# Two gated layers on one core: tile gates by tanh ahead of step 0, the first product by halves, TensorE occupied while it waits, and the first tile's waits and places reordered

## Chip, cores and metric

One core of one Trainium2 chip. The metric is the device time in microseconds (us) of one execution, the median of several runs. Times within an execution are from a hardware profile, counted from the start of its span.

## What is computed

A sequence of 6,080 tokens with 256 channels goes through a gated recurrence and two feed-forward layers of width 2,048. Cut to what matters:

```python
sig = 1.0 / (1.0 + np.exp(-f_logit))
f = lower_bound + (1.0 - lower_bound) * sig
h = f[:, t] * h + (1 - f[:, t]) * x[:, t]            # over t, the recurrence
# layer 1
h = x @ w_in
P = a[0] + a[1]*h + a[2]*h*h + a[3]*h*h*h
Q = 1.0 + abs(b[0])*abs(h) + abs(b[1])*h*h
x = (P / (Q + 1e-06)) @ w_out
# layer 2
r = np.maximum(x @ w_in2, 0.0)
out = (r * r) @ w_out2
```

## The kernel before

Channels lie on partitions (two halves k of 128), tokens run along the free axis in 12 tiles, the first (HEAD) of 448, the rest of 512. Each tile goes through 8 steps; a step covers two of the 16 chunks of 128 hidden channels. Step n belongs to tile n // 8. Every fp32 product is made of three fp32r matmuls, from operands split into a rounded part (`hi`) and the rest (`lo`), so a group "up" or "down" of one step is 12 matmuls. `up1` and `down1` are layer 1's products, `up2` and `down2` layer 2's. In step n TensorE does `up1(n)`, `down2(n-12)`, `down1(n-2)` and `up2(n-10)`; up to step 8 only `up1(n)` and `down1(n-3)`. The order on each engine is written out by hand, each engine runs its queue in order, and semaphores join them.

For one step of layer 1, ScalarE (ACT) makes a linear part and an absolute value from the product in PSUM (`linear_parts`, L347 to L353), later |q|, its logarithm and the exponential of the negative, which is 1/Q (`reciprocal`, L355 to L363). VectorE (DVE) makes the numerator (`numerator`, three operations, L448 to L451) and then for the step before it `quotient` (L453 to L469): `g_hi` (L458), the product back with Q (L460) and the rest (L464 in tile 0, L467 after). `g_lo` is made by GpSimd (POOL) in tile 0 (L543) and by VectorE after (L469). POOL also makes layer 2's `g_lo` (L550).

Ahead of each tile its gates are made: exponential and add on ScalarE (`exp_gate`, L302 and L304), four part reciprocals on VectorE (`reciprocal_part`, L417), an affine on ScalarE (`affine_gate`, L309), then on VectorE per half k the product with x and the scan (`scan`, L423 and L427), x rounded on ScalarE (L314, for tile 0 by halves L375), its rest on VectorE (L436, for tile 0 L491). Tile t+1's gates are spread over the steps of tile t.

The weights arrive in 16 pieces of 512 KB, in the order of their use; piece 0, 1, 3 and 5 are w_in of layer 1, piece 2, 4, 6 and 7 its w_out, 8 to 15 layer 2's. A piece is rounded on ScalarE (`round_piece`, L334) and its rest made on VectorE (pieces 1 to 5, before step 0, L497) or on POOL (`lo_piece`, L527). Loads are issued by the SyncE (SP) queue, three by ScalarE's (the second half of tile 0's gates and pieces 0 and 1). The product of layer 1 alternates between the PSUM tensors h1 and h2 in steps 0 to 7 (`h1_of`), then uses h1 alone, as h2 is layer 2's. The waits of which the text speaks:

```python
def h1_of(n):
    return h2 if n < STEPS and n % 2 else h1
...
need(pe, num_done, n - 1 if n <= STEPS else n)      # up1(n)
...
need(act, rest_done, n - 1)                          # ahead of step n's absolute value
...
pool.wait_ge(abs_done, n + 1)                        # POOL, step n
if n - 2 < STEPS:
    need(pool, rest_done, n - 1)
```

## Time and profile before

| | |
|---|---|
| median of 3 runs | 1124.93 us (1122.35 to 1128.16) |
| the profiled execution | 1124.51 us, its span 1122.7 us |
| TensorE (PE) busy | 1060.4 us, 94% of the span |
| VectorE (DVE) busy | 977.5 us, 87% |
| ScalarE (ACT) busy | 886.5 us, 79% |
| POOL busy | 246.4 us, 22% |
| mean granted TensorE clock | 0.983 of full |

Busy shares are means over the whole span. PEld in the rows is TensorE's loading of weights, which overlaps its matmuls. PEclk is the granted clock of TensorE as a share of full: 1.00 is 2.4 GHz, a matmul at 0.5 runs at 1.2 GHz. A name in `<-` reads output from inputs, with buffer numbers left out; `[3.58 <-DVE p_sb L451]` is idle time of the engine ahead of the instruction and what ended it.

### The profile page before, as it was taken

How to read it: one execution, taken by the hardware profiler on the slowest of the kernel's cores; microseconds unless marked ns; L12 is line 12 of the kernel's file. 1: busy time of each engine (PE TensorE's matmuls, PEld its weight loads, DVE VectorE, ACT ScalarE, POOL GpSimd, SP SyncE). 2: the span in 40 equal slices, each digit the busy share in tenths (PEclk: the TensorE clock that was granted, in tenths of full speed). 3: DMA queues.
4: the chain of work that ended last, by engine and by line, in shares of the span. 5: the costliest groups of instructions: out<-in, count | busy, mean ns of one | idle time of the engine just before them, and what ended most of it. 6: DMA issues, size and time to landing. Idle time of an engine off the chain costs nothing.

```text
span 1122.7 us, 12086 instructions
## 1 busy us (share of the span) xinstructions
PE 1060.4 (94%) x4608; PEld 876.0 (78%) x4608; DVE 977.5 (87%) x818; ACT 886.5 (79%) x894; POOL 246.4 (22%) x108
## 2 busy tenths in 40 slices
PE   3756999999999999999999999999999999999998
PEld 2545787888888888888888888888888888888876
...
DMA packets 16600, 27.83 MB, mean 25 GB/s; under 512 B 1184, under 2 KB 6048, under 8 KB 16544
## 3 DMA queue, kind: packets, MB, share of 16 engines
...
q10 hardware_dynamic: 688, 1.28, 0.3%
...
## 4 chain that ended last, share of the span: by engine, by line
PE 70%; DVE 19%; issue 5%; ACT 5%; DMA 0%; DVEq 0%; ACTq 0%
PE h L216 36%; PE y L216 35%; DVE p_sb L451 3%; DVE lin_sb L448 3%; DVE g_hi L458 3%; DVE gate_sb L417 2%; DVE q_sb L460 2%; DVE p_sb L467 2%; DVE g_lo L469 2%; ACT q_sb L353 1%; ACT lin_sb L351 1%; ACT relu_sb L341 1%; DVE x_lo L441 1%; ACT relu_sb L345 1%; DVE relu_sb L464 0%
## 5 line engine op out<-in xcount | busy, mean ns | idle before, releaser
L550 POOL TENSOR_TENSOR g_lo<-relu_sb,g_hi 128x1024 fp32r<-128x1024 f32 (+1 forms) x85 | 203.4, 2393 | 717.1 <-ACT q_sb L353 697.7
L216 PE MATMUL h<-x_hi,win_hi 128*128 128x512 f32 (+1 forms) x768 | 302.5, 394 | 35.6 <-DVE x_lo L491 16.5
L216 PE MATMUL y<-g_hi,wout_hi 128*128 128x512 f32 (+1 forms) x768 | 302.6, 394 | 23.6 <-POOL g_lo L543 14.3
L216 PE MATMUL h<-x_lo,win_hi 128*128 128x512 f32 (+1 forms) x768 | 300.7, 392 | 0.0
L216 PE MATMUL y<-g_hi,wout_lo 128*128 128x512 f32 (+1 forms) x768 | 300.7, 391 | 0.0
L216 PE MATMUL y<-g_lo,wout_hi 128*128 128x512 f32 (+1 forms) x768 | 300.6, 391 | 0.0
L216 PE MATMUL h<-x_hi,win_lo 128*128 128x512 f32 (+1 forms) x768 | 300.2, 391 | 0.0
L341 ACT ACTIVATE relu_sb<-h 128x1024 f32<-128x1024 f32 (+1 forms) x96 | 97.8, 1019 | 166.2 <-PE h L216 151.9
L216 PEld LDWEIGHTS h<-x_hi,win_hi 128*128 128x128 f32 x768 | 146.7, 191 | 67.4 <-issue 21.7
L216 PEld LDWEIGHTS y<-g_hi,wout_hi 128*128 128x128 f32 x768 | 146.0, 190 | 60.5 <-issue 16.4
L448 DVE TENSOR_TENSOR lin_sb<-lin_sb,h 128x1024 f32<-128x1024 f32 (+1 forms) x96 | 115.8, 1206 | 77.0 <-ACT q_sb L353 76.9
L216 PEld LDWEIGHTS h<-x_lo,win_hi 128*128 128x128 f32 x768 | 146.8, 191 | 28.9
L216 PEld LDWEIGHTS h<-x_hi,win_lo 128*128 128x128 f32 x768 | 146.6, 191 | 29.1
L216 PEld LDWEIGHTS y<-g_hi,wout_lo 128*128 128x128 f32 x768 | 146.2, 190 | 28.7
L216 PEld LDWEIGHTS y<-g_lo,wout_hi 128*128 128x128 f32 x768 | 146.3, 191 | 28.4
L351 ACT ACTIVATE lin_sb<-h,coef 128x1024 f32<-128x1024 f32 (+1 forms) x96 | 113.6, 1183 | 14.7 <-PE h L216 10.5
L458 DVE SCALAR_TENSOR_TENSOR g_hi<-p_sb,coef,r_sb 128x1024 fp32r<-128x1024 f32 (+1 forms) x96 | 124.9, 1302 | 0.0
L451 DVE SCALAR_TENSOR_TENSOR p_sb<-lin_sb,coef,h 128x1024 f32<-128x1024 f32 (+1 forms) x96 | 121.3, 1264 | 0.0
L449 DVE SCALAR_TENSOR_TENSOR q_sb<-q_sb,coef,h 128x1024 f32<-128x1024 f32 (+1 forms) x96 | 121.2, 1263 | 0.0
L460 DVE SCALAR_TENSOR_TENSOR q_sb<-q_sb,g_hi 128x1024 f32<-128x1024 f32 (+1 forms) x96 | 116.5, 1214 | 3.3
L467 DVE SCALAR_TENSOR_TENSOR p_sb<-p_sb,coef,q_sb 128x1024 f32<-128x1024 f32 x88 | 113.1, 1285 | 3.1
L353 ACT ACTIVATE q_sb<-h,coef 128x1024 f32<-128x1024 f32 (+1 forms) x96 | 105.0, 1094 | 13.4 <-DVE relu_sb L464 12.7
...
## 6 DMA issues: line engine op xcount, KB each, us to landing
...
hid_sb<-x_dram SPq DMA_DIRECT2D x11, 512.0 KB, 3.7
out_dram<-y_sb SPq DMA_DIRECT2D x10, 512.0 KB, 2.8
wout_raw<-moe_w_out_dram SPq DMA_DIRECT2D x8, 512.0 KB, 10.3
win_raw<-moe_w_in_dram SPq DMA_DIRECT2D x6, 512.0 KB, 9.3
win_raw<-moe_w_in_dram ACTq DMA_DIRECT2D x2, 512.0 KB, 6.9
...
hid_sb<-x_dram SPq DMA_DIRECT2D x1, 448.0 KB, 7.1
```

The lines of the kernel that those rows point to most:

```text
L216: last = nc.tensor.matmul(dst, w[wi], m[mi], start=start and i == 0, stop=stop and i == 2)
L341: act.activation(relu, h2[:, :, 0:tok], ACT.Relu).then_inc(relu_done, 1)
L351: act.activation(lin_sb[:, :, 0:wide(n)], h, ACT.Identity, scale=a_coef[3], bias=a_coef[2]).then_inc(lin_done, 1)
L353: act.activation(q_sb[:, n % 2, :, 0:wide(n)], h, ACT.Abs, scale=b1).then_inc(abs_done, 1)
L417: nc.vector.reciprocal(part, part).then_inc(gate_recip, 1)
L448: nc.vector.tensor_tensor(lin, lin, h, ALU.mult).then_inc(cubic_done, 1)
L449: nc.vector.scalar_tensor_tensor(out=q, in0=q, scalar=b0_abs, in1=h, op0=ALU.add, op1=ALU.mult).then_inc(signed_done, 1)
L451: nc.vector.scalar_tensor_tensor(out=p, in0=lin, scalar=a_coef[1], in1=h, op0=ALU.add, op1=ALU.mult).then_inc(num_done, 1)
L458: nc.vector.scalar_tensor_tensor(out=hi, in0=p, scalar=a_coef[0], in1=r, op0=ALU.add, op1=ALU.mult).then_inc(g1hi_done, 1)
L460: nc.vector.scalar_tensor_tensor(out=q, in0=q, scalar=Q_ONE, in1=hi.bitcast(F32), op0=ALU.add, op1=ALU.mult).then_inc(back_done, 1)
L467: nc.vector.scalar_tensor_tensor(out=p, in0=p, scalar=a_coef[0], in1=q, op0=ALU.add, op1=ALU.subtract).then_inc(rest_done, 1)
L550: nc.gpsimd.tensor_tensor(lo, act2, hi.bitcast(F32), ALU.subtract).then_inc(g2lo_done, 1)
```

## The change

- Tiles 0, 1 and 2 take their gates as tanh: sigmoid(z) = 0.5 + 0.5 tanh(z/2), so f = (lb/2 + 1/2) + (1/2 - lb/2) tanh(z/2). Exponential, add and reciprocals go for these tiles; tile 0's logits lie in a tensor of its own (`gate_first`), tile 2's in `y_sb`, so all three are loaded and put through tanh ahead of step 0. From tile 3 on the gates are as before. The kernel starts with the table set `exp_and_others` and loads `natural_log_exp_and_others` behind step 0's absolute value.
- x of tile 0 comes in two transfers; the two halves of x join the first product as each is ready (`up1_first`), x's second half is rounded behind piece 1 on ScalarE. Piece 1 moves from ScalarE's to SP's queue, and the gate logits of tiles 1 and 2 are issued ahead of piece 2.
- TensorE does ten matmuls of 512 columns, whose results are not used, as soon as piece 0 is rounded.
- In tile 0 the order on ScalarE becomes |q|, linear part, logarithm, absolute value, exponential; the absolute value of step n waits for the product with Q (`back_done`) of quotient n-2, which now goes to `relu_sb` and no longer overwrites q, and not for its rest.
- Pieces: ScalarE rounds 3 to 7 among steps 0 to 6 (`ROUND_AT`); VectorE rounds and splits piece 2 alone; POOL makes the rest of pieces 1 and 3 to 7, the latter in steps 0, 2, 3, 5 and 7 (`SPLIT_AT`).
- h1 and h2 alternate in steps 8 and 9 too; the first product of layer 2 waits for numerator 9 instead of 7.

```diff
+EARLY_GATES = 3
+
+AHEAD = 10
...
+        with nc.sbuf_tensor("gate_first", [P, KD, TOK], F32) as gate_first:
+            pass
...
-            return h2 if n < STEPS and n % 2 else h1
+            return h2 if n < STEPS + 2 and n % 2 else h1
...
+        def gate_of(t, k):
+
+            return (gate_first if t == 0 else y_sb if t == 2 else gate_sb)[:, k, 0:width(t)]
...
-        EARLY = range(1, 6)
+        AHEAD_PIECE = 2
...
+        SPLIT_AT = {0: (3,), 2: (4,), 3: (5,), 5: (6,), 7: (7,), **{n: (n,) for n in range(STEPS, len(pieces))}}
+        ROUND_AT = {0: (3,), 1: (4,), 2: (5,), 4: (6,), 6: (7,), **{n - 1: (n,) for n in range(STEPS, len(pieces))}}
...
-            load_f(0, 0)
+            gate_in(sp, 0, 0)
             sp.dma_start(coef[:, 0:8], coefs).then_inc(coef_in, 16)
-            load_x(0)
+            x0_in(sp, 0)
+            x0_in(sp, 1)
+            load_piece(sp, 1)
+            for t in (1, 2):
+                for k in range(KD):
+                    gate_in(sp, t, k)
             for c in range(2, len(pieces) // 2):
                 load_piece(sp, c)
-            for k in range(KD):
-                load_f(1, k)
             load_x(1)
             for c in range(len(pieces) // 2, len(pieces)):
...
+            def up1_first():
+
+                weight_wait(0, 0)
+                for k in range(KD):
+                    pe.wait_ge(x1lo_first[k], 1)
+                    for c in range(GC):
+                        last = three(h1[:, c, 0:HEAD], [z[:, k, c * P:(c + 1) * P] for z in win[0][:2]],
+                                     [z[:, k, 0:HEAD] for z in x1], k == 0, k == KD - 1)
+                last.then_inc(up1_done, 1)
...
-                    pe.wait_ge(x1lo_ready, t + 1)
-                need(pe, num_done, n - 1 if n <= STEPS else n)
+                    pe.wait_ge(x1lo_ready, t)
+                need(pe, num_done, n - 1 if n <= STEPS + 2 else n)
...
-                    pe.wait_ge(num_done, STEPS)
+                    pe.wait_ge(num_done, STEPS + 2)
...
+            pe.wait_ge(w_hi, 1)
+            for _ in range(AHEAD):
+                nc.tensor.matmul(y2[:, 0, :], win[0][0][:, 0, 0:P], win[0][0][:, 0, 0:TOK], start=True, stop=True)
...
-            act.preload_act_table_set("natural_log_exp_and_others")
+            act.preload_act_table_set("exp_and_others")
             gate_in(act, 0, 1)
-            for c in range(2):
-                load_piece(act, c)
+            load_piece(act, 0)
+
+            def tanh_gate(t, k):
+                act.wait_ge((f0_loaded, f_loaded, f2_loaded)[t][k], 16)
+                g = gate_of(t, k)
+                act.activation(g, g, ACT.Tanh, scale=0.5).then_inc(gate_tanh, 1)
...
+
+                if t < EARLY_GATES:
+                    act.wait_ge(gate_tanh, KD * t + k + 1)
+                    scale, bias = lb_half, lb_mid
+                else:
...
+
+                need(act, back_done if n - 2 < STEPS else rest_done, n - 1)
+                act.activation(q_sb[:, n % 2, :, 0:wide(n)], h1_of(n)[:, :, 0:wide(n)], ACT.Abs, scale=b1).then_inc(abs_done, 1)
...
             for k in range(KD):
-                exp_gate(0, k)
-            round_piece(0)
+                tanh_gate(0, k)
             act.wait_ge(coef_ready, 1)
             for k in range(KD):
                 affine_gate(0, k)
-                if k == 0:
-                    round_piece(1)
+            round_piece(0)
             for k in range(KD):
                 act.wait_ge(scanned, k + 1)
                 act.activation(x1[0][:, k, 0:HEAD], hid_sb[:, k, 0:HEAD], ACT.Copy).then_inc(x1hi_first[k], 1)
-            for c in range(2, EARLY.stop + 1):
-                round_piece(c)
+                if k == 0:
+                    round_piece(1)
+            for t in (1, 2):
+                for k in range(KD):
+                    tanh_gate(t, k)
...
-                if layer1(n):
-                    linear_parts(n)
+                if n == 1:
+                    absolute(n)
+                    linear(n)
+                    reciprocal(n - 1)
+                elif 0 < n < STEPS:
+                    positive(n - 1)
+                    linear(n)
+                    logarithm(n - 1)
+                    absolute(n)
+                    power(n - 1)
+                elif layer1(n):
+                    linear(n)
+                    absolute(n)
+                if n == 0:
+                    act.preload_act_table_set("natural_log_exp_and_others")
                 if s == 7 and t + 1 < TILES:
                     x1_round(t + 1)
-                if layer1(n - 1) and n < GROUPS:
+                if STEPS <= n < GROUPS:
                     reciprocal(n - 1)
-                if n == 0 or STEPS <= n + 1 < len(pieces):
-                    round_piece(n + 1 if n else STEPS - 1)
-                if n == 0:
-                    exp_gate(1, 0)
-                if s == 1 and t + 1 < TILES:
+                for c in ROUND_AT.get(n, ()):
+                    round_piece(c)
+                if s == 1 and EARLY_GATES <= t + 1 < TILES:
                     exp_gate(t + 1, 1)
                 if s == 3 and 0 <= t - 2 < TILES - 1:
...
+                if n < STEPS:
+                    rest = relu_sb[:, :, 0:HEAD]
+                    need(dve, g1lo_first, n)
+                    nc.vector.scalar_tensor_tensor(out=rest, in0=q, scalar=Q_ONE, in1=hi.bitcast(F32), op0=ALU.add, op1=ALU.mult).then_inc(back_done, 1)
+                    dve.wait_ge(back_done, n + 1)
+                    nc.vector.scalar_tensor_tensor(out=rest, in0=p, scalar=a_coef[0], in1=rest, op0=ALU.add, op1=ALU.subtract).then_inc(rest_done, 1)
+                    return
...
-                    need(dve, g1lo_first, n)
-                    nc.vector.scalar_tensor_tensor(out=relu_sb[:, :, 0:HEAD], in0=p, scalar=a_coef[0], in1=q,
-                                                   op0=ALU.add, op1=ALU.subtract).then_inc(rest_done, 1)
...
             for k in range(KD):
                 dve.wait_ge(x1hi_first[k], 1)
-                last = nc.vector.tensor_tensor(x1[1][:, k, 0:HEAD], hid_sb[:, k, 0:HEAD], x1[0][:, k, 0:HEAD].bitcast(F32), ALU.subtract)
-            last.then_inc(x1lo_ready, 1)
+                nc.vector.tensor_tensor(x1[1][:, k, 0:HEAD], hid_sb[:, k, 0:HEAD], x1[0][:, k, 0:HEAD].bitcast(F32), ALU.subtract).then_inc(x1lo_first[k], 1)
             keep_state(0)
-            for c in EARLY:
-                hi, lo, raw = piece_of(c)[1]
-                dve.wait_ge(w_hi, c + 1)
-                nc.vector.tensor_tensor(lo, raw, hi.bitcast(F32), ALU.subtract).then_inc(w_lo_early, 1)
+            hi, lo, raw = piece_of(AHEAD_PIECE)[1]
+            dve.wait_ge(w_loaded[AHEAD_PIECE], 16)
+            nc.vector.tensor_copy(hi, raw).then_inc(w_hi_dve, 1)
+            dve.wait_ge(w_hi_dve, 1)
+            nc.vector.tensor_tensor(lo, raw, hi.bitcast(F32), ALU.subtract).then_inc(w_lo_dve, 1)
...
-                    if s in (0, 1, 3, 4):
+                    if s in (0, 1, 3, 4) and t + 1 >= EARLY_GATES:
                         reciprocal_part(t + 1, (0, 1, 3, 4).index(s))
...
-                pool.wait_ge(w_hi, c + 1)
+                pool.wait_ge(w_hi, c + 1 if c < AHEAD_PIECE else c)
...
+            pool.wait_ge(x1lo_first[KD - 1], 1)
+            lo_piece(1)
...
-                if n < 2:
-                    lo_piece(EARLY.stop + n)
-                elif STEPS <= n < len(pieces):
-                    lo_piece(n)
+                for c in SPLIT_AT.get(n, ()):
+                    lo_piece(c)
```

How it moves instructions, first on ScalarE around the absolute value of step 3 of tile 0. `h1`/`h2` hold the product, `lin_sb` is the linear part, `q_sb<-h` the absolute value, `q_sb<-q_sb` is |q|, `r_sb` logarithm and exponential. Before:

```order
L351 ACTIVATE lin_sb<-h2,coef 128x2x448 [waits num_done,up1_done]
L353 ACTIVATE q_sb<-h2,coef 128x2x448 [waits rest_done]
L358 ACTIVATE q_sb<-q_sb 128x2x448 [waits signed_done]
L361 ACTIVATE r_sb<-q_sb,coef 128x2x448 [waits g1lo_first,q_done]
L363 ACTIVATE r_sb<-r_sb 128x2x448 [waits ln_done]
```

Now, from the rounding of piece 5 in step 2:

```order
L388 ACTIVATE win1_hi<-win1_raw 128x2x512 [waits w_loaded5]
L415 ACTIVATE q_sb<-q_sb 128x2x448 [waits signed_done]
L404 ACTIVATE lin_sb<-h2,coef 128x2x448 [waits num_done,up1_done]
L421 ACTIVATE r_sb<-q_sb,coef 128x2x448 [waits g1lo_first,q_done]
L410 ACTIVATE q_sb<-h2,coef 128x2x448 [waits back_done,up1_done]
L426 ACTIVATE r_sb<-r_sb 128x2x448 [waits ln_done]
```

The absolute value moved behind |q|, linear part and logarithm, and waits for `back_done` in place of `rest_done`.

The second place is POOL in tile 0, whose `g1_lo` TensorE waits for, and whose pieces stand between. Before:

```order
L527 TENSOR_TENSOR win1_lo<-win1_raw,win1_hi 128x2x512 [waits w_hi]
L527 TENSOR_TENSOR wout1_lo<-wout1_raw,wout1_hi 128x1024 [waits w_hi,abs_done] x2
L543 TENSOR_TENSOR g1_lo<-relu_sb,r_sb 128x2x448 [waits rest_done,abs_done] x4
L543 TENSOR_TENSOR g1_lo<-relu_sb,r_sb 128x2x448 [waits scanned,rest_done,abs_done] x2
```

Now:

```order
L608 TENSOR_TENSOR win1_lo<-win1_raw,win1_hi 128x2x512 [waits w_hi]
L608 TENSOR_TENSOR win1_lo<-win1_raw,win1_hi 128x2x512 [waits w_hi,x1lo_first1]
L608 TENSOR_TENSOR win1_lo<-win1_raw,win1_hi 128x2x512 [waits w_hi,abs_done]
L627 TENSOR_TENSOR g1_lo<-relu_sb,r_sb 128x2x448 [waits rest_done,abs_done]
L608 TENSOR_TENSOR wout1_lo<-wout1_raw,wout1_hi 128x1024 [waits w_hi]
L627 TENSOR_TENSOR g1_lo<-relu_sb,r_sb 128x2x448 [waits rest_done,abs_done]
L608 TENSOR_TENSOR win1_lo<-win1_raw,win1_hi 128x2x512 [waits w_hi]
L627 TENSOR_TENSOR g1_lo<-relu_sb,r_sb 128x2x448 [waits rest_done,abs_done] x2
L608 TENSOR_TENSOR wout1_lo<-wout1_raw,wout1_hi 128x1024 [waits w_hi]
L627 TENSOR_TENSOR g1_lo<-relu_sb,r_sb 128x2x448 [waits scanned,rest_done,abs_done] x2
```

Four of the pieces that VectorE or POOL took ahead of step 2 now follow a `g1_lo` directly.

## Rows read from the trace of the kernel before

**Rows 1.** The page: busy time, share of the span and instructions of each engine.

```profile
PE 1060.4 (94%) x4608; PEld 876.0 (78%) x4608; DVE 977.5 (87%) x818; ACT 886.5 (79%) x894; POOL 246.4 (22%) x108
```

**Rows 2.** Windows: stretch, length, each engine's busy us (instructions), granted clock, DMA share, GB/s.

```profile
31.00:81.60 50.60, 31.64 (x120) 26.90 (x120) 48.97 (x46) 33.66 (x37) 12.60 (x6) 0.83 0.06 18
81.60:111.10 29.50, 20.92 (x72) 16.86 (x72) 24.51 (x21) 18.98 (x21) 9.36 (x5) 0.82 0.07 18
111.10:172.30 61.20, 57.15 (x253) 48.19 (x253) 56.96 (x46) 51.85 (x54) 24.41 (x11) 0.97 0.03 9
172.30:1100.00 927.70, 920.86 (x4048) 760.04 (x4049) 818.98 (x678) 750.65 (x750) 192.72 (x80) 1.00 0.05 16
```

**Rows 3.** The chain of waits up to 125 us: start, us, what.

```profile
7.36 2.44 DVE gate_sb L417 x2
...
16.51 4.43 PE h L216 x12
...
23.07 1.09 DVE lin_sb L448
...
99.11 1.22 DVE lin_sb L448
...
111.13 4.36 PE y L216 x12
115.48 2.69 PE h L216 x12
```

**Rows 4.** Timeline of the start: start, us, engine, line, operation, out<-in.

```profile
0.73 1.28 ACT L294 ACT_TABLE_LOAD   x1 [0.73 <-PEq L565]
...
4.56 0.58 ACT L302 ACTIVATE gate_sb<-gate_sb 128x448 f32<-128x448 f32 x1 [2.55 <-DMA gate_sb<-f_logit_dram]
...
11.64 0.56 DVE L423 SCALAR_TENSOR_TENSOR hid_sb<-gate_sb,hid_sb 128x448 f32<-128x448 f32 x1
```

**Rows 5.** DMA issues at 1.64, 1.7 and 2.62 us: KB, us to landing.

```profile
hid_sb<-x_dram SPq DMA_DIRECT2D x1, 448.0 KB, 7.1
...
win_raw<-moe_w_in_dram ACTq DMA_DIRECT2D x1, 512.0 KB, 8.1
...
win_raw<-moe_w_in_dram SPq DMA_DIRECT2D x1, 512.0 KB, 9.8
```

**Rows 6.** Timeline of DVE and ACT in steps 3 and 4.

```profile
44.28 1.09 DVE L448 TENSOR_TENSOR lin_sb<-lin_sb,h 128x896 f32<-128x896 f32 x1 [1.14 <-ACT q_sb L353]
...
50.78 1.75 DVE L417 RECIPROCAL gate_sb<-gate_sb 128x256 f32<-128x256 f32 x1
50.89 1.01 ACT L353 ACTIVATE q_sb<-h,coef 128x896 f32<-128x896 f32 x1 [2.21 <-DVE relu_sb L464]
...
52.44 1.03 DVE L448 TENSOR_TENSOR lin_sb<-lin_sb,h 128x896 f32<-128x896 f32 x1
```

**Rows 7.** Timeline of DVE and POOL at 81, 91 and 169 us.

```profile
81.50 1.15 DVE L458 SCALAR_TENSOR_TENSOR g_hi<-p_sb,coef,r_sb 128x896 fp32r<-128x896 f32 x1
...
90.68 2.36 POOL L527 TENSOR_TENSOR win_lo<-win_raw,win_hi 128x1024 fp32r<-128x1024 f32 x1
90.98 1.27 DVE L451 SCALAR_TENSOR_TENSOR p_sb<-lin_sb,coef,h 128x1024 f32<-128x1024 f32 x1
...
92.17 1.82 DVE L458 SCALAR_TENSOR_TENSOR g_hi<-p_sb,coef,r_sb 128x896 fp32r<-128x896 f32 x1
...
168.75 2.38 POOL L527 TENSOR_TENSOR wout_lo<-wout_raw,wout_hi 128x1024 fp32r<-128x1024 f32 x1
...
169.85 2.37 DVE L436 TENSOR_TENSOR x_lo<-hid_sb,x_hi 128x1024 fp32r<-128x1024 f32 x1
```

**Rows 8.** Timeline of PE in the first product and at step 9.

```profile
17.39 0.57 PE L216 MATMUL h<-x_hi,win_lo 128*128 128x448 f32 x1
17.76 0.57 PE L216 MATMUL h<-x_hi,win_hi 128*128 128x448 f32 x1
...
92.31 0.80 PE L216 MATMUL h<-x_hi,win_hi 128*128 128x512 f32 x1 [3.58 <-DVE p_sb L451]
```

More of the change, by code:

```diff
@@ L406, in _ @@
                     affine_gate(t + 1, 1)
-                if s == 7 and t + 2 < TILES:
+                if s == 7 and EARLY_GATES <= t + 2 < TILES:
                     exp_gate(t + 2, 0)
@@ L476, in g2_rest @@
                 nc.vector.tensor_tensor(lo, act2, hi.bitcast(F32), ALU.subtract).then_inc(g2lo_last, 1)
-            for i in range(4):
-                reciprocal_part(0, i)
-                if i == 0:
-                    dve.wait_ge(coef_in, 16)
-                    nc.vector.tensor_scalar(lb_one, lb, -1.0, 1.0, ALU.mult, ALU.add)
-                    nc.vector.memset(carry, 0.0).then_inc(carried, 1)
-                    nc.vector.memset(q_one, Q_ONE)
-                    nc.vector.scalar_tensor_tensor(out=b0_abs, in0=b0_abs, scalar=-1.0, in1=b0_abs, op0=ALU.mult, op1=ALU.max).then_inc(coef_ready, 1)
+            nc.vector.memset(carry, 0.0).then_inc(carried, 1)
+            nc.vector.memset(q_one, Q_ONE)
+            dve.wait_ge(coef_in, 16)
+            nc.vector.tensor_scalar(lb_one, lb, -1.0, 1.0, ALU.mult, ALU.add)
+            nc.vector.tensor_scalar(lb_half, lb, -0.5, 0.5, ALU.mult, ALU.add)
+            nc.vector.tensor_scalar(lb_mid, lb, 0.5, 0.5, ALU.mult, ALU.add)
+            nc.vector.scalar_tensor_tensor(out=b0_abs, in0=b0_abs, scalar=-1.0, in1=b0_abs, op0=ALU.mult, op1=ALU.max).then_inc(coef_ready, 1)
             dve.wait_ge(coef_ready, 1)
```

81 lines of the change are left out of this document (48 added, 33 removed).

## Prediction, made before the result was known

> **What bounds the kernel now.** I read the page first, then the windows, then the chain of waits, then the timeline of each engine up to 180 us. On the page TensorE (PE) is busy for 94% of the span [rows 1], but that is a mean over unlike stages, and the windows part them [rows 2]. From 172.3 to 1100 us it is busy 920.86 of 927.7 us at the full clock: nothing done elsewhere can shorten that stretch, it can only start earlier. From 31 to 81.6 us it is busy 31.64 of 50.6 us, at a mean granted clock of 0.83, while VectorE (DVE) is busy 48.97 us. From 81.6 to 111.1 us it idles 8.6 us, and from 111.1 to 172.3 us only 4.05 us. So the edit is worth what it takes from the time until TensorE is fed without gaps, and every microsecond gained there stays.
>
> The chain says what that time hangs on [rows 3]: reciprocals of tile 0's gates, the first product at 16.51 us, and the numerator of step 0 at 23.07 us. From there to step 9 (99.11 us) ten numerators follow one another on VectorE. The step period shows in [rows 6]: numerator of step 3 at 44.28, of step 4 at 52.44. The 8.16 us hold six VectorE operations, one reciprocal of 1.75, and 1.1 us in which VectorE waits for ScalarE's absolute value, which itself sat 2.21 us waiting for the last operation of the quotient (rest_done).
>
> **The sum, part by part.** I call S(n) the start of step n's numerator on VectorE. Before: S(0) 23.07, S(9) 99.11.
>
> 1. *Tanh for tile 0.* Gone from the path: two exponentials with their adds and four reciprocals. Tanh starts where the exponential did, at 4.56, and I give it the same 0.58 [rows 4]. The second one ends near 5.6, the affine behind it by 6.5. The recurrence then waits for x: its first half, now 224 KB, lands between the midpoint of before's x transfer, (4.56 + 8.74)/2 = 6.6 (at 4.56 the gate half ahead of it had landed [rows 4]), and its end, 1.64 + 7.1 = 8.74 [rows 5]; I take 7.0. It was 11.64 [rows 4]. Piece 1 has as many KB in front of it as before (1,920 with itself), so it lands at 1.7 + 8.1 = 9.8 again [rows 5]; its rounding (1.05) is now queued on ScalarE ahead of x_hi's second half and makes that 0.35 us late. Both halves are ready at 7.0 + 4.87 + 0.35 = 12.2, against 16.51.
>
> 2. *TensorE kept busy.* Its ten matmuls start after the rounding of piece 0, at 8.2. Low-clock spacing is 17.76 - 17.39 = 0.37 us for 448 columns [rows 8], so 0.42 for 512: ten take 4.3 and end at 12.5. They delay the first product by 0.3 and bring the clock forward. That product took 4.43 us [rows 3]; at the higher clock a group of twelve takes 2.5 (2.69 with its last matmul's tail [rows 3]). I take 2.7, bounds 2.5 and 4.5. It ends at 15.2, was 20.94: **5.7 us**. Products by halves cost nothing: the same twelve matmuls, and the halves are hidden behind the ten.
>
> 3. *Steps 0 to 2.* S(0) = 15.2 + 2.15 = 17.35. The four tanh of tiles 1 and 2 lie ahead of it on ScalarE, 11.1 to 13.4; the last needs 2,944 KB landed, as many as piece 3 before, which landed at 2.62 + 9.8 = 12.4 [rows 5]. They are hidden, with 1.8 us to spare. The second table load (1.28 in [rows 4]) and the rounding of piece 3 run beside the numerator of step 0; S(1) = 17.35 + 3.2 + 1.25 = 21.8 with no slack. The Trainium skill, ScalarE: Activation LUTs, section What ACT_TABLE_LOAD costs, adds a drain of about 1.38 us to each switch; by that S(1) would be 1.1 us later and the whole 1112.8. I keep 1.28, the row. Step 2 waits for ScalarE, which has nine operations of about 1 us between 20.6 and 29.3: S(2) = 29.4. Piece 2's rounding and rest on VectorE (2 x 1.2 at most) end by 16.1 and are hidden.
>
> 4. *Absolute value ahead of the rest (back_done), no reciprocals.* VectorE's period falls to its six operations, 3.05 + 3.4 = 6.45 us. With the two scans of tile 1 steps 5 and 6 carry 1.92 more each; before, the scan covered the wait for ScalarE, so those two steps gain little.
>
> 5. *Against it: four pieces moved from VectorE to POOL.* POOL's part in steps 2, 3, 5 and 7 becomes g_lo (2.09) plus a piece (2.36), 4.45 us from about S(n), while the numerator lasts 3.05. The next VectorE operation reads two SBUF operands. [Rows 7] shows what that costs: g_hi takes 1.15 with POOL quiet, but 1.82 when it starts while POOL still works on a piece, and x_lo 2.37; each ends 0.95 to 1.1 after POOL. The numerator's operations, with one operand in PSUM, do not stretch (1.27 beside POOL). So g_hi ends at S + 5.5 instead of S + 4.3: **1.2 us** in each of the four steps, 4.8 in all. The Trainium skill, SBUF — State Buffer, section Who interferes with whom, calls this an exclusive lock, the second to issue blocked until the first finishes. By that rule the whole operation comes behind POOL, which adds 0.2 at each place, 1 us in the sum; I go by the row. Bounds: 0 and 1.4 a step.
>
>    S(3) = 29.4 + 7.65 = 37.05, S(4) = 44.7, S(5) = 51.2, S(6) = 51.2 + 6.45 + 1.2 + 1.9 = 60.75, S(7) = 69.1. Numerator 7 ends at 72.15, POOL at 69.1 + 0.15 + 4.45 = 73.7, x_lo at 74.8: tile 1's first product starts at 75.0, was 81.64. **6.6 us**, little more than after the first product: the step gains and the collisions nearly cancel, the wait of step 2 included.
>
> 6. *h1/h2 alternate for two steps more.* The product of step 8 takes 4.65 as before, so S(8) = 88.65 - 6.6 = 82.05. Step 9's product no longer waits for the numerator of step 8: the wait of 3.58 before 92.31 [rows 8] goes. Late next is the absolute value of step 9, behind quotient 7, whose g_hi waits for POOL's piece 8 (until 86.5, ends 87.5; back 88.65): S(9) = 89.8, was 99.11: **9.3 us**. Quotient 8 with its wait for piece 9 (5.9) and x_lo of y (1.0), and no reciprocal of 1.75 between them: TensorE's next product starts at 89.8 + 3.55 + 5.9 + 1.0 + 0.1 = 100.35, was 111.13 [rows 3]: **10.8 us**.
>
> 7. *From there to 172 us.* Two more reciprocals (3.5) leave VectorE and two exponentials with adds leave ScalarE; TensorE's idle 4.05 us is the ceiling, nothing the floor, since a group of matmuls may now wait for quotient 9. I take 2.0, the middle: TensorE's share of the work there is fixed. **12.8 us** in all.
>
> The profiled execution took 1124.51 us (span 1122.7, 1.8 around it), 0.4 below the median of 1124.93. 1124.5 - 12.8 = **1111.7**.
>
> **Rivals.**
> *A. POOL's pieces cost VectorE nothing.* If POOL's pieces finish in time, item 5 is not paid: 12.8 + 4.8 = 17.6, so 1107. For it: the pieces of steps 8 to 10 collided before too, so nothing new is paid there. Against: up to 172 us five operations of this kind start while POOL works, and all five stretch, as the two in [rows 7]. 0.15.
> *B. The start is queued.* ScalarE takes its queue in order, and x_hi, tanh and the table load now stand behind landings. If piece 1 lands as late as 12.4 (2.6 more) and the switch costs 1.1 more: 12.8 - 3.7 = 9.1, so 1115.4. 0.13.
> *C. Given back in tile 1.* TensorE falls to the lower clock at each new wait, as after the 3.58 in [rows 8] (a matmul of 0.80) and in the stretch at 0.82 [rows 2]. Two or three groups more at that clock, 2 us each, and item 7 at its floor: 12.8 - 2 - 6 = 5, so 1119.7. 0.04.
> *D. Slower: the ten matmuls and the shorter gaps never bring the clock up.* Place: from the first product to that of step 16 (172.3 before), 40 groups of twelve matmuls. At the lower clock 26 groups of 448 columns at 4.45 and 14 of 512 at 5.1 take 187 us; from 12.5 that ends at 200, 27 us later than before, so 1152. It decides once some three quarters of those matmuls run low: 102 us at the full clock, 187 at the lower, and 165 are there until 178. Against: the mean clock there was 0.82 to 0.97 with longer gaps [rows 2]. 0.02.
> That the change does not do what it says cannot be seen in a wait removed on the path: the reciprocals are gone from the program. What can fail is the clock at the first product, and that is the upper bound of item 2.
>
> **How the numbers follow.** Forecast 0.66, A 0.15, B 0.13, C 0.04, D 0.02. The forecast's own bounds: x half at 8.7 (+1.7), the clock at the first product (+1.8), POOL 0 to 1.4 a step, item 7 0 to 4.05. They rarely add, so 1107 to 1117; with A's low side and B the range is 1105.5 to 1118.0, which leaves C, D and the tails outside. A measurement of this kernel can tell about 0.5% (5.6 us) from no change. Faster by more, under 1119.3: forecast, A, B and a part of C, 0.93; within: 0.05; slower: 0.02.
>
> **What would show it.** Right: first real matmul between 12 and 13 us and its group under 3.5; S(1) near 22, S(2) near 29.5; g_hi of 2.2 to 2.4 us in steps 2, 3, 5, 7 and of 1.15 in 4 and 6; the product of step 8 at 75, of step 16 near 159.5; the stretch behind it unchanged. Wrong: matmul spacing of 0.37 through tile 0, a table load with a pause of over a microsecond behind it, x_hi's second half waiting for piece 1, or TensorE idling over 5 us between steps 10 and 16.

## The result and the profile after

The changed kernel takes 1116.36 us (median of 4 runs, 1115.52 to 1117.29), the kernel before 1124.75 in its 4 runs beside it (1122.35 to 1128.16). The ratio is 0.992, with a 95% interval from 0.990 to 0.9941: 8.4 us less, where 12.8 were forecast. The profiled execution took 1116.45 us with a span of 1114.7.

The windows of the changed kernel come first, cut where the program's places now lie: up to 75.0 us tile 0, up to 100.3 the first steps of tile 1, up to 159.5 the rest of tile 1. Columns as in [rows 2].

```profile
12.50:20.00 7.50, 5.19 (x24) 4.43 (x24) 7.10 (x8) 6.58 (x10) 2.85 (x1) 1.00 1.08 364
20.00:75.00 55.00, 34.99 (x132) 29.30 (x132) 52.24 (x46) 41.07 (x44) 24.14 (x11) 0.81 0.25 85
75.00:100.30 25.30, 19.04 (x69) 16.06 (x70) 20.84 (x18) 13.29 (x13) 9.18 (x5) 0.75 0.07 21
100.30:159.50 59.20, 56.03 (x257) 47.53 (x255) 55.01 (x44) 52.12 (x53) 23.67 (x11) 1.00 0.03 9
159.50:1090.00 930.50, 921.03 (x4041) 759.65 (x4041) 820.38 (x679) 752.52 (x753) 194.03 (x81) 1.00 0.05 16
```

In tile 0 VectorE is now busy 52.24 of 55.0 us, so it is what bounds there, and TensorE's mean clock is no better than before (0.81, against 0.83 in [rows 2]). In the last window TensorE idles 9.5 us of 930.5.

The timeline of the changed kernel's start, columns as in [rows 4]:

```profile
7.24 0.63 DVE L503 SCALAR_TENSOR_TENSOR hid_sb<-gate_first,hid_sb 128x448 f32<-128x448 f32 x1 [2.31 <-DMA hid_sb<-x_dram]
7.69 2.40 POOL L608 TENSOR_TENSOR win_lo<-win_raw,win_hi 128x1024 fp32r<-128x1024 f32 x1 [7.25 <-ACT win_hi L388]
7.91 3.14 DVE L507 TENSOR_TENSOR_SCAN hid_sb<-gate_first,coef,hid_sb 128x448 f32<-128x448 f32 x1
...
11.60 1.15 DVE L507 TENSOR_TENSOR_SCAN hid_sb<-gate_first,coef,hid_sb 128x448 f32<-128x448 f32 x1
...
13.41 0.44 PE L242 MATMUL h<-x_hi,win_hi 128*128 128x448 f32 x1 [1.11 <-DVE x_lo L572]
...
17.16 1.00 ACT L410 ACTIVATE q_sb<-h,coef 128x896 f32<-128x896 f32 x1
18.18 1.28 ACT L472 ACT_TABLE_LOAD   x1
19.47 1.06 ACT L388 ACTIVATE win_hi<-win_raw 128x1024 fp32r<-128x1024 f32 x1
...
22.69 1.09 DVE L528 TENSOR_TENSOR lin_sb<-lin_sb,h 128x896 f32<-128x896 f32 x1 [1.23 <-ACT lin_sb L404]
```

Two scans of the same shape: 3.14 us the first, 1.15 the second. The first one starts 0.2 us behind GpSimd's rest of piece 0 and ends 1.0 behind that one's end (10.09). The table load takes 1.28, and ScalarE's next operation starts 1.29 after it began: there is no pause behind it.

Then three places further on, from the timeline of the changed kernel: step 2's quotient, the first product of tile 1, and that of tile 2 (step 16).

```profile
32.34 2.39 POOL L608 TENSOR_TENSOR wout_lo<-wout_raw,wout_hi 128x1024 fp32r<-128x1024 f32 x1
33.38 2.30 DVE L538 SCALAR_TENSOR_TENSOR g_hi<-p_sb,coef,r_sb 128x896 fp32r<-128x896 f32 x1
...
72.87 2.34 POOL L608 TENSOR_TENSOR wout_lo<-wout_raw,wout_hi 128x1024 fp32r<-128x1024 f32 x1
73.66 2.63 DVE L516 TENSOR_TENSOR x_lo<-hid_sb,x_hi 128x1024 fp32r<-128x1024 f32 x1
76.35 0.79 PE L242 MATMUL h<-x_hi,win_hi 128*128 128x512 f32 x1 [6.87 <-DVE x_lo L516]
...
158.41 2.39 POOL L608 TENSOR_TENSOR wout_lo<-wout_raw,wout_hi 128x1024 fp32r<-128x1024 f32 x1
159.51 2.37 DVE L516 TENSOR_TENSOR x_lo<-hid_sb,x_hi 128x1024 fp32r<-128x1024 f32 x1
161.94 0.50 PE L242 MATMUL h<-x_hi,win_hi 128*128 128x512 f32 x1 [2.26 <-DVE x_lo L516]
162.27 0.40 PE L242 MATMUL h<-x_lo,win_hi 128*128 128x512 f32 x1
...
163.03 0.63 PE L242 MATMUL h<-x_lo,win_hi 128*128 128x512 f32 x1
```

Each time the VectorE operation that starts beside a piece of GpSimd's ends about a microsecond after it. The last three rows show something else: 1.1 us into step 16's product the matmuls' recorded times go from 0.40 to 0.63 us, the low clock, and the product, twelve matmuls, takes 4.6 us. Before, the same product stood behind the same gap (2.25 us) and went on at 0.39 and took 3.0:

```profile
172.28 0.50 PE L216 MATMUL h<-x_hi,win_hi 128*128 128x512 f32 x1 [2.25 <-DVE x_lo L436]
...
173.52 0.39 PE L216 MATMUL h<-x_hi,win_lo 128*128 128x512 f32 x1
```

This is where the gain stood at each place:

| place | before, us | after, us | gained | forecast |
|---|---|---|---|---|
| first product starts | 16.51 | 13.41 | 3.1 | 4.0 |
| S(0) | 23.07 | 18.26 | 4.8 | 5.7 |
| S(3), S(4) | 44.28, 52.44 | 38.01, 45.88 | 6.3, 6.6 | 7.2, 7.7 |
| tile 1's first product (step 8) | 81.64 | 76.35 | 5.3 | 6.6 |
| S(9) | 99.11 | 91.72 | 7.4 | 9.3 |
| first y product of tile 1 | 111.13 | 102.16 | 9.0 | 10.8 |
| tile 2's first product (step 16) | 172.28 | 161.94 | 10.3 | 12.8 |
| second scan of the next tile | 241.20 | 232.86 | 8.3 | 12.8 |

Behind the last line the distance stays (943.26 against 934.90 for the scan of a late tile: 8.4; the two spans differ by 8.0). So 0.9 us is missing from the first scan on, 1.3 at step 8, 1.8 at the y product, 2.5 at step 16, and 2.0 more are lost behind it, in a stretch that the forecast called unchanged.

### The profile page after: what moved, and what is told of

It is laid out like the page before. It is cut to its first block, busy times and chain, and to the rows that moved or that the text cites. A ratio compares the mean times of both kernels' runs of the same rounds, so it can differ in the third digit from the quotient of the medians.

```text
span 1114.7 us, 12185 instructions
## 1 busy us (share of the span) xinstructions
PE 1061.4 (95%) x4618; PEld 876.4 (79%) x4618; DVE 966.8 (87%) x805; ACT 881.9 (79%) x888; POOL 256.5 (23%) x112
## 4 chain that ended last, share of the span: by engine, by line
PE 72%; DVE 16%; issue 6%; ACT 5%; DMA 0%; POOL 0%; SPq 0%; DVEq 0%; ACTq 0%; POOLq 0%
PE h L242 36%; PE y L242 36%; DVE g_hi L538 3%; DVE lin_sb L528 2%; DVE p_sb L531 2%; DVE p_sb L549 2%; DVE q_sb L547 2%; DVE gate_sb L497 1%; ACT q_sb L410 1%; DVE g_lo L551 1%; ACT lin_sb L404 1%; ACT relu_sb L395 1%; DVE x_lo L521 1%; ACT relu_sb L399 1%; DVE relu_sb L543 1%
## 5 line engine op out<-in xcount | busy, mean ns | idle before, releaser
L538 DVE SCALAR_TENSOR_TENSOR g_hi<-p_sb,coef,r_sb 128x1024 fp32r<-128x1024 f32 (+1 forms) x96 | 130.3, 1358 | 0.0
L421 ACT ACTIVATE r_sb<-q_sb,coef 128x1024 f32<-128x1024 f32 (+1 forms) x96 | 109.8, 1144 | 2.9
L551 DVE TENSOR_TENSOR g_lo<-p_sb,r_sb 128x1024 fp32r<-128x1024 f32 x88 | 107.8, 1225 | 3.1
```

The source lines that it names most:

```text
L421: act.activation(r, q, ACT.Ln, bias=q_one).then_inc(ln_done, 1)
L538: nc.vector.scalar_tensor_tensor(out=hi, in0=p, scalar=a_coef[0], in1=r, op0=ALU.add, op1=ALU.mult).then_inc(g1hi_done, 1)
L551: nc.vector.tensor_tensor(lo, p, r, ALU.mult).then_inc(g1lo_done, 1)
```

## The experiments

My theory after this reading: (a) the 0.9 at the start and 1.1 at each x_lo come from a VectorE operation with two operands in SBUF running into a piece of GpSimd's; (b) the 2 us behind step 16 are the clock. Against (a): the DMA traffic of the start slows the scan, or the pieces cost the same wherever they are done. Against (b): the later tiles wait for something that the change made late. The other runs undo one part of the change each, to price it; none undoes the tanh of tiles 0 and 1, so that part has no price of its own. Ratios are against the kernel before, run on the same chip; spans are those of the profiled executions. "In the median" is a difference of medians of two jobs, in which the kernel before itself differed by up to 0.7 us (1124.75 to 1125.45), so less than about 1 us is not told apart.

**The start: piece 0's rest on VectorE.**

```diff
             for k in range(KD):
                 scan(0, k)
+            hi, lo, raw = piece_of(0)[1]
+            dve.wait_ge(w_hi, 1)
+            nc.vector.tensor_tensor(lo, raw, hi.bitcast(F32), ALU.subtract).then_inc(w_lo_first, 1)
...
-            lo_piece(0)
-
             pool.wait_ge(x1lo_first[KD - 1], 1)
```

The waits for the rests are renumbered to match, here and in the runs with pieces on VectorE below.

> Theory: tile 0's first scan took 3.14 us instead of 1.15 because POOL was working on the rest of piece 0 (7.69 to 10.09 us) and the scan reads two SBUF operands. With that rest made by VectorE behind the two scans (1.2 us) and POOL quiet, the first scan takes 1.15 again, the first real matmul starts near 12.8 (13.41 in the changed kernel) and all behind it 0.5 to 0.7 us earlier: about 1115.7 against 1116.4. Rival: the scan is long because transfers of x and weights land at that time; then it stays at 3.1, VectorE does 1.2 us more ahead of the first product, and the time rises to about 1117.5.

1115.54 us, ratio 0.9924 (0.9912 to 0.9936). The timeline of its start:

```profile
7.80 1.15 DVE L507 TENSOR_TENSOR_SCAN hid_sb<-gate_first,coef,hid_sb 128x448 f32<-128x448 f32 x1
...
10.57 1.20 DVE L572 TENSOR_TENSOR win_lo<-win_raw,win_hi 128x1024 fp32r<-128x1024 f32 x1
...
12.45 0.44 PE L242 MATMUL h<-x_hi,win_hi 128*128 128x448 f32 x1 [0.60 <-DVE x_lo L575]
```

The scan is back at 1.15 with the same transfers running, so it was GpSimd and not the DMA. The first matmul starts at 12.45 and S(0) is 17.30, what the forecast had (12.5 and 17.35). At step 16 the kernel is 1.5 us ahead of the changed one (160.47), and its product takes 4.6, low clock again. In the profiled executions 1.8 us of span are left of it (1112.9); the medians differ by 0.8, with intervals that overlap, so the time alone would not show it.

**No matmuls ahead of the first product**; it leaves out the ten whose result is not used.

```diff
-AHEAD = 10
+AHEAD = 0
```

> The ten matmuls ahead of the first product are left out; their results are not used, so the output is the same. Theory: the first products then start at the same 13.4 but run at the lower clock for their first microseconds, as before (twelve in 4.4 us), so the product of step 0 ends 1.5 to 2.0 us later and the step 0 numerator starts at 20 instead of 18.26; 1118.1. Rival: the lower clock is hidden, because what follows waits for ScalarE and VectorE anyway (four tanh, the table load): numerator 1 within 0.5 us of 22.69 and 1116.4 unchanged.

1119.32 us, ratio 0.9952 (0.9938 to 0.9965). The first two matmuls of its first product, from the timeline:

```profile
13.70 0.71 PE L242 MATMUL h<-x_hi,win_hi 128*128 128x448 f32 x1 [13.70 <-DVE x_lo L572]
14.21 0.57 PE L242 MATMUL h<-x_lo,win_hi 128*128 128x448 f32 x1
```

A matmul is recorded at 0.57 here and at 0.37 in the changed kernel; the first 24 end at 21.29 instead of 18.60, and S(0) is 20.66 instead of 18.26. The ten matmuls are worth 2.4 us at S(0), 2.8 at step 16 (164.74) and 3.0 in the median, more than the 1.7 expected.

**The first product whole**, behind both halves of x.

```diff
                 for k in range(KD):
                     pe.wait_ge(x1lo_first[k], 1)
+                for k in range(KD):
                     for c in range(GC):
...
```

> The first product waits for both halves of x before its first matmul. Theory (as I forecast): halves are worth nothing by themselves, but since the second half came late (14.01 against 13.3 for the first), the first matmul starts at 14.1 instead of 13.41 and step 0's numerator 0.7 us later: 1117.1. Rival: the matmuls hidden behind the wait leave numerator 1 where it was, 22.69: 1116.4.

1119.09 us, ratio 0.9946 (0.9934 to 0.9958). The timeline of its first product:

```profile
14.18 0.44 PE L242 MATMUL h<-x_hi,win_hi 128*128 128x448 f32 x1 [2.05 <-DVE x_lo L573]
14.46 0.37 PE L242 MATMUL h<-x_lo,win_hi 128*128 128x448 f32 x1
...
15.34 0.58 PE L242 MATMUL h<-x_hi,win_lo 128*128 128x448 f32 x1
```

The gap behind the ten matmuls is 2.05 instead of 1.11 us, the clock falls 1.2 us into the product, and S(0) is 20.29: 2.0 later, 2.7 in the median. The forecast gave the halves no worth of their own, and this run's expectation (1117.1, rival 1116.4) missed too: it had the later start, 0.8, but not the clock. That the halves matter because they keep the gap short is the likely reading, not a shown one: the same product stayed up behind a gap of 1.74 us in the run with pieces 4 to 7 on VectorE, and was low behind 1.07 in the run with the reciprocal alone, below.

**Pieces 4 to 7 on VectorE**, in the same steps behind the quotient.

```diff
+                if n in DVE_SPLIT_AT:
+                    hi, lo, raw = piece_of(DVE_SPLIT_AT[n])[1]
+                    dve.wait_ge(w_hi, DVE_SPLIT_AT[n])
+                    nc.vector.tensor_tensor(lo, raw, hi.bitcast(F32), ALU.subtract).then_inc(w_lo_step, 1)
```

`DVE_SPLIT_AT` is `{2: 4, 3: 5, 5: 6, 7: 7}`, and GpSimd's `SPLIT_AT` loses these four.

> The rest of pieces 4 to 7 is made by VectorE (1.2 us each) in the same steps 2, 3, 5, 7, POOL does only g_lo there. Theory: on POOL each piece costs VectorE 1.2 us of waiting (g_hi 2.3 to 2.4 instead of 1.15), on VectorE it costs 1.13 of work, so g_hi takes 1.15 everywhere and the time stays within 1 us: 1115 to 1117; the product of step 8 starts earlier by about 1.4 since x_lo no longer waits for POOL. Rival: POOL's help is worth its full length, the long g_hi has another cause; then VectorE has 4.5 us more and the time rises to about 1120.

1115.29 us, ratio 0.9922 (0.9909 to 0.9936). Its step 2, from the timeline:

```profile
33.37 1.15 DVE L542 SCALAR_TENSOR_TENSOR g_hi<-p_sb,coef,r_sb 128x896 fp32r<-128x896 f32 x1
...
36.75 1.22 DVE L597 TENSOR_TENSOR wout_lo<-wout_raw,wout_hi 128x1024 fp32r<-128x1024 f32 x1
36.98 2.98 POOL L635 TENSOR_TENSOR g_lo<-relu_sb,r_sb 128x896 fp32r<-128x896 f32 x1 [4.60 <-DVE relu_sb L549]
37.88 1.08 DVE L532 TENSOR_TENSOR lin_sb<-lin_sb,h 128x896 f32<-128x896 f32 x1
```

g_hi is back at 1.15 (2.30 in the changed kernel), and the piece costs VectorE 1.13 of its own: S(3) is 37.88 instead of 38.01, S(7) 70.46 instead of 70.57. GpSimd's help with these pieces is worth nothing (1.1 us less in the median without it, with intervals that overlap). What the run gains is at the x_lo of tile 1 (1.22 instead of 2.63): step 8's product starts at 74.82, 1.5 earlier. The collision works the other way too: GpSimd's g_lo takes 2.98 here beside VectorE's piece, against 2.10 in the changed kernel's step 2.

**The absolute value waits for the rest again.**

```diff
-                need(act, back_done if n - 2 < STEPS else rest_done, n - 1)
+                need(act, rest_done, n - 1)
```

> The absolute value waits for the rest again (rest_done), the order on ScalarE stays. Theory: VectorE then waits 1.0 to 1.1 us for ScalarE in the steps without a scan (3, 4, 5), and in step 2 not, since ScalarE is late there anyway; numerator 7 starts about 3.3 us later (73.9 for 70.57), 1119.5. Rival: TensorE or POOL set the pace of tile 0, nothing moves: 1116.4.

1121.46 us (12 runs, 1119.12 to 1125.16), ratio 0.9976 (0.9964 to 0.9988). Its step 4, from the timeline:

```profile
47.21 1.01 ACT L410 ACTIVATE q_sb<-h,coef 128x896 f32<-128x896 f32 x1 [2.44 <-DVE relu_sb L545]
48.32 1.09 DVE L528 TENSOR_TENSOR lin_sb<-lin_sb,h 128x896 f32<-128x896 f32 x1 [1.21 <-ACT q_sb L410]
```

The old wait is back (1.14 in [rows 6]). The kernel is late by 1.4 us at S(3), 2.4 at S(4), 3.6 at S(5), 3.5 at step 8's product (79.82), 4.2 at S(9) and 6.6 at step 16's product (168.53). Of the 6.6, 1.6 are the clock: a product at 117.30 takes 4.6 us behind a gap of 2.01, where in the changed kernel it takes 3.0 (112.31) behind 1.96. Near the end it is the other way round: behind a gap of 2.03 us a product stays up here (1076.9) and falls in the changed kernel (1070.18). 5.1 us are left in the median, more than the 3.1 expected. Of the parts that a run undid it is the largest.

**h1 and h2 alternate in tile 0 only**, as before, with the waits on the numerator that belong to it.

```diff
-            return h2 if n < STEPS + 2 and n % 2 else h1
+            return h2 if n < STEPS and n % 2 else h1
```

> h1 and h2 alternate up to step 7 only, as before; all else as in the changed kernel. Theory: step 9's product waits again for numerator 8 (ends 87.4): it starts near 87.5 instead of 83.75 and takes over 4 us after a gap of 3.6, so numerator 9 starts at about 94.5 instead of 91.72; 2.5 to 3 us slower, 1119. Rival: numerator 9 hangs on quotient 7 and POOL's piece 8 alone, and the alternation is worth less than 1 us: 1117.

1115.58 us, ratio 0.9917 (0.9903 to 0.993). The wait of 3.58 us returns and the places are late by some 2.3 us: S(9) 94.19 instead of 91.72, the y product 104.59 instead of 102.16, step 16 164.15 instead of 161.94. Yet the end isn't late. The timeline of its step 16 tells why:

```profile
164.15 0.51 PE L242 MATMUL h<-x_hi,win_hi 128*128 128x512 f32 x1 [2.27 <-DVE x_lo L516]
...
165.19 0.40 PE L242 MATMUL h<-x_lo,win_hi 128*128 128x512 f32 x1
```

The gap is the same as in the changed kernel (2.27 against 2.26), and here the clock stays up: the product takes 3.0 instead of 4.6. From step 16's product to the end of the span it is 949.7 us here, 952.8 in the changed kernel and 950.4 in the one before. Of the 3.1 between the first two, 1.6 are this product, and as much is another near the end: behind a gap of 2.03 us in both, it takes 3.0 here (1070.91) and 4.6 in the changed kernel (1070.18). All five executions of this run had a mean granted clock of 0.986, all four of the changed kernel 0.980 to 0.983. So the alternation gains 2.2 us up to step 16, and the clock takes them back at two places: in the median it is worth nothing, against the 2.5 to 3 expected.

That settles (b) for the most part. Of the 2.0 us behind step 16, 1.6 are lost with the clock in the product itself. The other 0.4 are in the wait ahead of the second y product, 1.41 us (at 191.05) against 1.03 (at 199.40 before). That is a wait and not the clock, it is there with the alternation undone too, and what makes it longer is open.

**Tile 2's gates by exponential and reciprocal again.**

```diff
-EARLY_GATES = 3
+EARLY_GATES = 2
```

and the loads, the place and the tanh of tile 2's gates undone with it.

> Tile 2's gates are made as before (exponential, add, reciprocal in steps 7 to 13), tiles 0 and 1 by tanh. Theory: four reciprocals (7 us) come back to VectorE in steps 8, 9, 11 and 12; those of steps 8 and 9 cost up to 1.7 each on the way to the product of step 10's y, those of 11 and 12 partly fill waits and keep g_hi clear of POOL, which costs 0.8 each now. The product of step 16 starts 2.5 to 4 us later than 161.94; 1119.5. Rival: TensorE covers them, as its stretch from 102 us is nearly full: within 0.8 of 1116.4.

1120.52 us (6 runs), ratio 0.9957 (0.9945 to 0.9969). From the timeline, ahead of its y product:

```profile
101.15 1.75 DVE L497 RECIPROCAL gate_sb<-gate_sb 128x256 f32<-128x256 f32 x1
102.81 1.03 DVE L521 TENSOR_TENSOR x_lo<-y,x_hi 128x896 fp32r<-128x896 f32 x1
...
103.89 0.79 PE L242 MATMUL y<-g_hi,wout_hi 128*128 128x512 f32 x1 [3.50 <-DVE x_lo L521]
```

The reciprocal stands between the quotient and the x_lo that TensorE waits for: the gap is 3.50 instead of 0.90, its y product runs at the low clock, and step 16 is 2.9 us late (164.88). Tanh for tile 2 is worth 4.2 in the median, 2.6 in the spans of the profiled executions, of which this one was the fastest of its six. And the same reciprocal stands there in every tile from 3 on, in the changed kernel too. This gave the last experiments.

**A version without the crossings**: piece 0 as above, piece 7's rest behind the x_lo of tile 1, piece 15's rest a step later than the x_lo of tile 2.

```diff
-        SPLIT_AT = {0: (3,), 2: (4,), 3: (5,), 5: (6,), 7: (7,), **{n: (n,) for n in range(STEPS, len(pieces))}}
+        SPLIT_AT = {0: (3,), 2: (4,), 3: (5,), 5: (6,), 7: (7,), **{n: (n,) for n in range(STEPS, len(pieces) - 1)}, len(pieces): (len(pieces) - 1,)}
...
+                if n == STEPS - 1:
+                    pool.wait_ge(x1lo_ready, 1)
                 for c in SPLIT_AT.get(n, ()):
```

> Three collisions taken off the path: piece 0's rest on VectorE behind the scans, piece 7's rest on POOL only after x_lo of tile 1 is made, piece 15's in step 16 instead of 15. Theory: x_lo of tile 1 takes 1.2 instead of 2.63 and x_lo of tile 2 1.2 instead of 2.37; the product of step 8 starts 2 us earlier (74.3), that of step 16 2.5 to 3.5 us earlier (near 159), and the gap ahead of it shrinks from 2.26 to about 1, so that its product runs at the higher clock (3.0 instead of 4.6): 1112.0. Rival: the time won before step 16 is lost in TensorE's fixed work between 102 and 160 us, and only 1 us stays: 1115.4.

1113.22 us, ratio 0.9892 (0.9879 to 0.9905). Both x_lo take 1.22, step 16's product starts at 158.06 behind a gap of 1.10 and takes 3.0. But the start of 3.9 us over the changed kernel does not reach the end (3.3 in span). The timeline ahead of its second y product:

```profile
182.03 1.23 DVE L551 TENSOR_TENSOR g_lo<-p_sb,r_sb 128x1024 fp32r<-128x1024 f32 x1
183.18 1.74 DVE L497 RECIPROCAL gate_sb<-gate_sb 128x256 f32<-128x256 f32 x1
184.84 1.16 DVE L521 TENSOR_TENSOR x_lo<-y,x_hi 128x1024 fp32r<-128x1024 f32 x1
...
186.05 0.50 PE L242 MATMUL y<-g_hi,wout_hi 128*128 128x512 f32 x1 [1.88 <-DVE x_lo L521]
...
187.33 0.63 PE L242 MATMUL y<-g_hi,wout_lo 128*128 128x512 f32 x1
```

The fall of the clock has moved there: gap 1.88, product 4.47 instead of 3.0.

**Piece 15 alone a step later**, on the changed kernel: of the diff above only the line of SPLIT_AT.

> The changed kernel, with only the rest of piece 15 on GpSimd moved from step 15 to step 16, away from the x_lo of tile 2. Collision and clock: x_lo takes 1.22 instead of 2.37 us, step 16's product starts 1.1 earlier after a gap near 1.1 instead of 2.26, and takes 3.0 instead of 4.6; 2 to 3 us less, about 1113.5 to 1114.5. Rival (the y product at 186 us then gets a longer gap and falls to the low clock, as in the uncrossed version): the product of step 16 takes 3.0, the one at 186 takes 4.5, and the time is 1115 to 1116. Rival: the gap is from something else: no change, 1116.4.

1115.24 us, ratio 0.9916 (0.9901 to 0.9931). Step 16's product starts at 159.72 behind a gap of 1.11 (after: 161.94, 2.26) and takes 3.0. The product at 187.73 then has a gap of 1.90 and takes 4.6. That is the first rival of the expectation: the clock's 1.6 us move on. Of the 2.2 us at step 16, 1.1 are the collision, and 0.7 lie in step 8's product, which took 4.45 us instead of 5.1 with no edit near it. The time is 1.1 under the changed kernel, with intervals that overlap.

**The reciprocal out of the way**, alone on the changed kernel, then with the version above.

```diff
-                    if s in (0, 1, 3, 4) and t + 1 >= EARLY_GATES:
-                        reciprocal_part(t + 1, (0, 1, 3, 4).index(s))
+                    if s in (0, 2, 3, 4) and t + 1 >= EARLY_GATES:
+                        reciprocal_part(t + 1, (0, 2, 3, 4).index(s))
```

> The changed kernel, with only VectorE's second reciprocal of each later tile moved from behind step 1 to behind step 2. It touches nothing ahead of 179 us: step 16's product starts as in the changed kernel (161.9) and takes 4.6. If that reciprocal holds up the x_lo of the y products, the waits of TensorE on it behind 180 us fall by 1 to 3 us, and the time is 1113.5 to 1115.5. Rival: it doesn't, 1116 to 1117.

1111.0 us (1108.81 to 1112.13), ratio 0.9875 (0.9856 to 0.9894): 5.4 us under the changed kernel, more than expected. In its profiled execution the start was 1.7 us late at S(0) (19.92), although the program is the changed kernel's there. The timeline of its first product:

```profile
14.18 0.57 PE L242 MATMUL h<-x_lo,win_hi 128*128 128x448 f32 x1
```

Its matmuls stand at 0.57 us up to 16.4, as in the run without the ten matmuls, behind a gap of 1.07 (1.11 in the changed kernel). So the ten matmuls don't bring the clock up in time in every execution. The run's two executions at a mean granted clock of 0.986 took 1108.81 and 1110.12 us, the two at 0.980 1111.88 and 1112.13. Still the span is 1108.4: from step 16's product to the end 945.5 us, against 952.8. Of these 7.3, 1.6 are the clock near the end: the product behind the gap of 2.03 takes 3.0 here.

> The uncrossed version (piece 0's rest on VectorE, piece 7's rest behind the x_lo of tile 1, piece 15's in step 16), and VectorE's second reciprocal of each later tile (1.74 us) moved from behind step 1 of the tile before to behind step 2, so that it no longer stands ahead of the x_lo for the y product. In the uncrossed version TensorE waits 1.88 us at 186.05 for that x_lo and 3.4 in the tiles behind 190, and the product at 186.05 then takes 4.47 instead of 3.0. If the reciprocal is the cause: the wait at about 186 falls to 0.2 to 1.0 us, the product there takes 3.0, some 1 to 3 us go from the later tiles, and the time is 1109 to 1111. Rival: the x_lo waits for ScalarE's copy, not for the reciprocal, or the reciprocal's new place delays g_hi of step 2: no gain, 1112.5 to 1115.

1105.25 us (1105.05 to 1105.33), ratio 0.9824 (0.9809 to 0.9839): 20.2 us under the kernel before in the same job (1125.45), 11.1 under the changed one. It beats both, and the low end of its expectation (1109 to 1111) by 4 us. The timeline ahead of its second y product:

```profile
183.18 1.22 DVE L551 TENSOR_TENSOR g_lo<-p_sb,r_sb 128x1024 fp32r<-128x1024 f32 x1
184.32 1.22 DVE L521 TENSOR_TENSOR x_lo<-y,x_hi 128x1024 fp32r<-128x1024 f32 x1
...
185.59 0.50 PE L242 MATMUL y<-g_hi,wout_hi 128*128 128x512 f32 x1 [0.30 <-DVE x_lo L521]
```

And what was waiting at this line over the whole run, for the changed kernel and then for this one (releaser or waiter, us, times):

```profile
L521 DVE TENSOR_TENSOR x_lo<-y,x_hi x12: 1086/1160/1226, 101.0 to 1055.7; 128x1024 fp32r<-128x1024 f32 x11, 128x896 fp32r<-128x896 f32 x1
...
  PE y L242: 5.7, 10
```

```profile
L521 DVE TENSOR_TENSOR x_lo<-y,x_hi x12: 1083/1225/1226, 99.2 to 1046.2; 128x1024 fp32r<-128x1024 f32 x11, 128x896 fp32r<-128x896 f32 x1
...
  ACT x_hi L373: 10.3, 10
...
  PE y L242: 1.0, 2
```

TensorE's waits fall from 5.7 us in ten tiles to 1.0 in two, and now VectorE waits a microsecond in each tile for ScalarE's x_hi: the bound at this place has changed hands. The version without the crossings had 6.4 here. From step 16's product to the end it takes 944.3 us, against its 953.3: 9.0 less, of which 1.5 are the product that no longer falls to the low clock. In the window from 190 to 1090 us 3951 matmuls fit instead of 3925, which at 0.228 us each (894.18 / 3925) is 5.9 more. The remaining 1.6 are the gap at the y product, 0.30 instead of 1.88. Of the 5.9, 1.6 are the clock again: the product behind the gap of 2.03 near the end takes 4.6 in the version without the crossings (1066.88) and 3.0 here (1060.69). Without the clock's share the reciprocal's move is worth 9.0 - 1.5 - 1.6 = 5.9 here and 7.3 - 1.6 = 5.7 alone.

## Why the prediction was right, and where it was not

The time fell inside the range, faster by more than 0.5% as forecast, and by two thirds of the amount. The number is nearer to rival B's 1115.4 than to the forecast's 1111.7, but B's mechanism did not come: ScalarE rounds piece 1 at 11.56, right behind x_hi's first half and without a wait for its landing, and the table switch costs 1.28. By the prediction's own steps:

1. *Tanh start.* The x half landed in time for a start at 7.24 (7.0 forecast); piece 1 and the halves of x_hi came as worked out. What failed is the cost of the recurrence: 4.87 us was read from a stretch of the kernel before in which GpSimd was quiet, and the first scan now runs into piece 0's rest. 2.0 us on the scan, 0.9 on the first matmul. The run with piece 0 on VectorE shows it: 12.45, where 12.5 stood. The prediction priced this very collision for g_hi in item 5 and did not look for it here.
2. *Ten matmuls.* Right in kind: in the window from 12.5 24 matmuls take 5.19 us, 2.6 a product (2.7 forecast), recorded at 0.37 each from the second on. The granted clock can't tell it here, as it reads 1.00 from 7.6 us on, where the ten matmuls take 4.63 us, the pace of the low clock (4.3 in the prediction's estimate). Worth 2.4 at S(0), where 4.43 - 2.7 = 1.7 was taken. It isn't certain in each execution, as the run with the reciprocal alone shows. "Products by halves cost nothing" missed what they save: 2.0 at S(0) in the one trace.
3. *Steps 0 to 2.* From S(0) on as forecast: 4.43 and 7.57 us to the next two steps (4.45 and 7.6), though all 0.9 later than forecast by item 1; the tanh of the later tiles hidden, the table load 1.28. The Trainium skill, ScalarE: Activation LUTs, section What ACT_TABLE_LOAD costs, has a drain of about 1.38 us on top; by the rows at 18.18 and 19.47 there was none in this place, and S(1) came without it.
4. and 5. *Absolute value and pieces.* Right: g_hi 2.30, 2.42, 2.42 in steps 2, 3 and 5 and 1.15 in 4 and 6, periods of 7.75, 7.87, 6.61 and 9.69 behind steps 2 to 5 (7.65, 7.65, 6.5, 9.55). The Trainium skill, SBUF — State Buffer, section Who interferes with whom, has the second operation wait until the first is done. The rows shown agree but for 0.1 to 0.2 us: each that starts during a piece ends 0.95 to 1.1 us after it, where alone it takes 1.15 or 1.22. Rival A, where GpSimd has the pieces done in time and the 4.8 us are not paid, did not come: the 1.2 were paid. What the forecast left out is the other side, that VectorE would pay 1.13 itself; so this part of the change neither gains nor loses. The periods are each 0.1 to 0.2 longer than forecast, which makes S(7) 1.5 late and step 8's product 1.35, the 0.9 of item 1 included.
6. *Alternation.* The wait of 3.58 is gone and is back when that part is undone; but the 2.2 us that it gains up to step 16 don't reach the end (1115.58 without it). S(8) to S(9) is 7.88 us (7.75 forecast); but step 8's product took 5.1 us instead of 4.65, so S(8) and all behind it are 0.45 later than at item 5.
7. *Up to 172 us.* Tile 1's rest gave 1.4 (10.34 - 8.97), 2.0 was taken. The step that failed by most is the assumption behind it, that the stretch from step 16 on is unchanged and every microsecond stays. 2.0 were given back there, 1.6 to the low clock in step 16's product and 0.4 to the wait at 191.05.

So of the missing 4.4 us 0.9 is the scan, 0.45 the longer periods, 0.45 step 8's product, 0.6 tile 1's rest, and 2.0 lie behind step 16. Rival C had the right mechanism, a product more at the low clock, with most of it in the wrong tile: 1.6 us in tile 2's first product, and 0.45 in step 8's. The last experiments add what the forecast didn't see at all: the stretch behind 172 us, "nothing done elsewhere can shorten it", holds 5.7 to 5.9 us that one reordered reciprocal gives back, the clock's share left out. TensorE busy for 99.3% of it had looked like a floor, but the 6.8 us of idle time in [rows 2] were waits, and the busy time too held slow matmuls.
